# Packed attention and two feed-forward layers on one core: packing with one head per 32 array columns, and another order of work for the first batch

## What was changed

Packing: `packed` now gives each head its own 32 columns of the array and only its own 64 columns of v: 4 products for each chunk instead of 2, 20 for each group. The result of a group is 128 rows of 64 values, and `norm1` writes them twice, side by side, so that transposing and placing stay as they were. This holds for all batches.

First batch:

- `warm` issues plain products of zeros: 8 before the first scores, 6 between them and the transposes.
- VectorE copies group 0's transposes (`copy_t1_first`), ScalarE group 1's. Both groups are packed in a row, then both are transposed.
- `softmax2_first` runs the second softmax in two halves of 288 columns (operations with x2 below), and subtracts the first quarter of M block 0 in its middle and the rest behind it. `first1(0)` waits for one half at a time.
- M block 1 moves into step 0, block 2 into step 1, block 3 into step 8 (it was block 0 and 1 ahead of the loop, 2 and 3 in steps 0 and 1). Blocks 1 and 3 use the side banks.
- GpSimd starts its splits only when both halves of the second softmax are done (`at_first`).
- The loads are issued in another order: the second half of q, the rest of p and k of batch 1 come before most of w_out, and v of batch 1 before its last two parts.

```diff
-        return 2 * (n % 2) if b == 0 else SIDE
+        return n if b == 0 and n in (0, 2) else SIDE
...
-            sp.dma_start(PT[:, 1:B, :, :], packs_in[:, 1:B, :, :]).then_inc(p_in[1], 16)
             load_w_in1(1)
             load_w_in1(2)
+            load_q(0, 1)
+            sp.dma_start(PT[:, 1:B, :, :], packs_in[:, 1:B, :, :]).then_inc(p_in[1], 16)
+            load_k(1)
+            load_w_out(1, w_out1, w_out1_in)
             load_w_in1(3)
-            load_w_out(1, w_out1, w_out1_in)
-            load_q(0, 1)
+            load_v(1)
             load_w_out(2, w_out1, w_out1_in)
             load_w_out(3, w_out1, w_out1_in)
-            load_k(1)
-            load_v(1)
...
+            pool.wait_ge(at_first, 2)
             for i in range(FC):
...
+            def warm(times):
+                for _ in range(times):
+                    nc.tensor.matmul(banks[:, SIDE + 1, 0:P], OS1[:, 0, 0:P], OS1[:, 0, 0:P], start=True, stop=True)
...
                 for c in range(NCK):
-                    for a in range(2):
-                        pr = 2 * g + a
-                        last = nc.tensor.matmul(banks[a * 2 * NP:(a + 1) * 2 * NP, pk_bank(n), 0:P],
-                                                PR1[:, n % 2, c * P + a * 2 * NP:c * P + (a + 1) * 2 * NP],
-                                                V[:, c, pr * P:(pr + 1) * P], start=(c == 0), stop=(c == NCK - 1))
+                    for h in range(PAIRS):
+                        last = nc.tensor.matmul(banks[h * NP:(h + 1) * NP, pk_bank(n), 0:D],
+                                                PR1[:, g, c * P + h * NP:c * P + (h + 1) * NP],
+                                                V[:, c, (PAIRS * g + h) * D:(PAIRS * g + h + 1) * D],
+                                                start=(c == 0), stop=(c == NCK - 1))
...
                 if c == 0:
-                    pe.wait_ge(mb_ready, MT)
+                    pe.wait_ge(mb_ready, 6)
...
                 if b == 0 and m < 2:
-                    m_block(0, 2 + m)
+                    m_block(0, 1 + m)
+                if b == 0 and m == 8:
+                    m_block(0, 3)
...
-                nc.vector.tensor_scalar(PN[:, n % 2, :], banks[:, pk_bank(n), 0:P], sum1[:, n % 2:n % 2 + 1], None,
-                                        ALU.mult).then_inc(pn_done, 1)
+                nc.vector.tensor_scalar(PN[:, n % 2, :].rearrange("p (s d) -> p s d", s=2),
+                                        banks[:, pk_bank(n), 0:D].unsqueeze(1).to_broadcast([P, 2, D]),
+                                        sum1[:, n % 2:n % 2 + 1], None, ALU.mult).then_inc(pn_done, 1)
...
+                for k in range(KM):
+                    nc.vector.transpose(AT_RAW[:, 0, 1, k, :], E2[:, k, :]).then_inc(back2_first, 1)
+                for k in range(KM):
+                    dve.wait_ge(high2_first, k + 1)
+                    nc.vector.tensor_tensor(AT[:, 0, 1, k, :], AT_RAW[:, 0, 1, k, :], read(AT[:, 0, 0, k, :]),
+                                            ALU.subtract).then_inc(at_first, 1)
+                m_first_low(1, NB, mb_ready, 2)
```

More of the change, by code:

```diff
@@ L350, in packed @@
                 b, g = divmod(n, 2)
-                pe.wait_ge(tcopy_done, n + 1)
+                if n == 0:
+                    pe.wait_ge(tcopy_first, 1)
+                else:
+                    pe.wait_ge(tcopy_done, n)
                 if g == 0:
@@ L370, in m_block @@
                     pe.wait_ge(w_in1_in[n], 16)
-                    pe.wait_ge(ppc_ready, 2)
-                    if n >= 2:
-                        pe.wait_ge(mb_ready, 2 * n - 2)
+                    if n == 0:
+                        pe.wait_ge(ppc_ready, 2)
+                    elif n == 1:
+                        pe.wait_ge(turn2_first, 2)
+                    elif n == 3:
+                        pe.wait_ge(s1_act, 2)
+                        pe.wait_ge(s1_dve, 2)
                 elif n == 0:
-                    pe.wait_ge(dve_max2, 4 * b + 1)
+                    pe.wait_ge(dve_max2, 4 * b - 1)
                 else:
@@ L404, in first1 @@
                 if i == 0:
-                    pe.wait_ge(at_ready, w + 1)
-                if u == 0 and f == 0:
+                    wait(pe, at_ready, w)
+                if c == 0:
+                    pe.wait_ge(m_first, 1)
+                if u == 0 and f == (1 if c < 4 else 0):
                     pe.wait_ge(mb_ready, MT * (w // 2) + 2 * n + 2)
@@ L490, in _ @@
             transpose1(1)
[L491 removed]
+            pe.wait_ge(zeroed, 3)
             packed(0)
+            packed(1)
             packed_t(0)
[L494 removed]
             packed_t(1)
@@ L535, in exp2, with exp2_half, high2_half @@
             def exp2(w):
-                act.wait_ge(sub2_done, w + 1)
+                act.wait_ge(sub2_done, w)
                 nc.scalar.activation(E2[:, :, :], E2[:, :, :], ACT.Exp, scale=SCALE).then_inc(exp2_done, 1)
+            def exp2_half(k):
+                act.wait_ge(sub2_first, k + 1)
+                nc.scalar.activation(E2[:, k, :], E2[:, k, :], ACT.Exp, scale=SCALE).then_inc(exp2_first, 1)
+            def high2_half(k):
+                act.wait_ge(back2_first, k + 1)
+                nc.scalar.copy(AT[:, 0, 0, k, :], AT_RAW[:, 0, 1, k, :]).then_inc(high2_first, 1)
             def high2(w):
-                act.wait_ge(back2_done, w + 1)
+                act.wait_ge(back2_done, w)
                 nc.scalar.copy(AT[:, w % 2, 0, :, :], AT_RAW[:, w % 2, 1, :, :]).then_inc(at_high, 1)
@@ L595, in _ @@
                 if b == 0 and m < 2:
-                    m_round(0, 2 + m)
+                    m_round(0, 1 + m)
+                if b == 0 and m == 8:
+                    m_round(0, 3)
                 if b >= 1 and m == 0:
@@ L689, in _, with m_first_low, softmax2_first @@
             wide = lambda ap: ap.unsqueeze(2).to_broadcast([P, KM * TB, NP])
+            def m_first_low(f0, f1, done, by):
+                cols = slice(f0 * P, f1 * P)
+                nc.vector.tensor_tensor(MB[:, 0, 1, :, cols], banks[:, 0:KM, cols], read(MB[:, 0, 0, :, cols]),
+                                        ALU.subtract).then_inc(done, by)
+            def softmax2_first():
+                half = lambda ap, k: ap[:, k * TB:(k + 1) * TB]
+                spread = lambda ap, k: half(ap, k).unsqueeze(2).to_broadcast([P, TB, NP])
+                rows = lambda k: E2[:, k, :].rearrange("p (t j) -> p t j", j=NP)
+                dve.wait_ge(s2_done, 1)
+                for k in range(KM):
+                    nc.vector.transpose(E2[:, k, :], BK[:, k, 0:U1]).then_inc(turn2_first, 1)
+                for k in range(KM):
+                    dve.wait_ge(turn2_first, k + 1)
+                    nc.vector.tensor_reduce(half(max2, k), rows(k), AX.X, ALU.max).then_inc(max2_first, 1)
+                for k in range(KM):
+                    dve.wait_ge(max2_first, k + 1)
+                    nc.vector.tensor_tensor(rows(k), rows(k), spread(max2, k), ALU.subtract).then_inc(sub2_first, 1)
+                dve.wait_ge(m_high, 2)
+                m_first_low(0, 1, m_first, 1)
+                for k in range(KM):
+                    dve.wait_ge(exp2_first, k + 1)
+                    nc.vector.tensor_reduce(half(sum2, k), rows(k), AX.X, ALU.add).then_inc(sum2_first, 1)
+                dve.wait_ge(sum2_first, 2)
+                nc.vector.tensor_scalar(sum2, sum2, EPS, None, ALU.add).then_inc(sum2_first, 1)
+                dve.wait_ge(sum2_first, 3)
+                nc.vector.reciprocal(sum2, sum2).then_inc(sum2_first, 1)
+                dve.wait_ge(sum2_first, 4)
+                for k in range(KM):
+                    nc.vector.tensor_tensor(rows(k), rows(k), spread(sum2, k), ALU.mult).then_inc(norm2_first, 1)
+                for k in range(KM):
+                    dve.wait_ge(norm2_first, k + 1)
+                    nc.vector.transpose(AT_RAW[:, 0, 1, k, :], E2[:, k, :]).then_inc(back2_first, 1)
+                for k in range(KM):
+                    dve.wait_ge(high2_first, k + 1)
+                    nc.vector.tensor_tensor(AT[:, 0, 1, k, :], AT_RAW[:, 0, 1, k, :], read(AT[:, 0, 0, k, :]),
+                                            ALU.subtract).then_inc(at_first, 1)
+                m_first_low(1, NB, mb_ready, 2)
```

62 lines of the change are left out of this document (34 added, 28 removed).

## The program it belongs to

```python
batch, n_heads, seq, head_dim, n_pack = 8, 8, 576, 64, 32
def sm_attn(qq, kk, vv):
    s = scale * np.matmul(qq, kk.transpose(0, 1, 3, 2))
    s = s - np.max(s, axis=-1, keepdims=True)
    a = np.exp(s)
    a = a / (np.sum(a, axis=-1, keepdims=True) + 1e-09)
    return np.matmul(a, vv)
p_packed = sm_attn(p, k, v)
out = sm_attn(q, p_packed, p_packed)
x = out.transpose(0, 2, 1, 3).reshape(4608, 512)
h = x @ w_in;  x = (h - np.tanh(h)) @ w_out               # layer 1, 2048 wide
h = x @ w_in2; return (s * np.maximum(h, 0)**2 + b) @ w_out2   # layer 2, 2048 wide
```

## Baseline

| | |
|---|---|
| runs (3), median | 1521.37 us (1520.62 to 1522.84) |
| the profiled execution | 1520.11 us |
| its span (first to last instruction) | 1518.3 us |
| TensorE busy | 1496.2 us, 99% |
| weight loads of TensorE busy | 1304.0 us, 86% |
| VectorE busy | 641.6 us, 42% |
| ScalarE busy | 611.7 us, 40% |
| GpSimd busy | 158.2 us, 10% |
| chain of waits that ended last | TensorE 98%, VectorE 1% |

### One profiled run, no edit

The page is one execution under the profiler, slowest core; times in us unless marked ns, Lnnn a source line. Parts: engine busy times, 40 slices in busy tenths (PEclk is TensorE's granted clock), DMA queues, the critical chain, the costliest instruction groups (busy, mean ns, idle before and its releaser), DMA issues.

```text
span 1518.3 us, 22663 instructions
## 1 busy us (share of the span) xinstructions
PE 1496.2 (99%) x9504; PEld 1304.0 (86%) x9504; DVE 641.6 (42%) x1202; ACT 611.7 (40%) x1185; POOL 158.2 (10%) x95
## 2 busy tenths in 40 slices
PE   5999999999999999999999999999999999999999
PEld 2999989899998989999888888888888888888887
DVE  5755555555555555565432223232322223232222
ACT  3344344444434444444433333333333334343433
POOL 4600000000000000002930102020100202020000
PEclk9999999999999999999999999999999999999999
DMA  9312121021212101032201001010100101010000
GB/s 354 101 47 79 48 65 62 1 81 46 79 48 65 62 4 46 17 128 99 99 0 56 1 0 56 1 56 1 56 1 3 54 0 56 1 56 0 28 1 28
DMA packets 48885, 75.38 MB, mean 50 GB/s; under 512 B 1936, under 2 KB 26640, under 8 KB 48784
## 3 DMA queue, kind: packets, MB, share of 16 engines
q1 hardware_dynamic: 48784, 73.93, 14.8%
HBM read 55.05 MB, written 18.87 MB: 49 GB/s over the span
## 4 chain that ended last, share of the span: by engine, by line
PE 98%; DVE 1%; DMA 0%; ACT 0%; issue 0%; SPq 0%; DVEq 0%
PE banks L167 31%; PE banks L168 31%; PE banks L169 31%; PE banks L381 2%; PE banks L357 1%; PE banks L396 1%; PE banks L337 1%; PE banks L345 1%; DMA kT<-k_T 0%; DVE m_parts L685 0%; PE banks L365 0%; PE banks L346 0%; DVE g_low L808 0%; DVE probs L716 0%; DVE probs2T_parts L725 0%
## 5 line engine op out<-in xcount | busy, mean ns | idle before, releaser
L167 PE MATMUL banks<-g_high,w_out_parts 128*128 128x288 f32 (+1 forms) x1600 | 534.0, 334 | 0.0
L169 PE MATMUL banks<-g_high,w_out_parts 128*128 128x288 f32 (+1 forms) x1600 | 525.8, 329 | 0.0
L168 PE MATMUL banks<-g_low,w_out_parts 128*128 128x288 f32 (+1 forms) x1600 | 525.6, 329 | 0.0
L167 PEld LDWEIGHTS banks<-g_high,w_out_parts 128*128 128x128 f32 x1600 | 300.2, 188 | 60.8 <-issue 37.2
L169 PEld LDWEIGHTS banks<-g_high,w_out_parts 128*128 128x128 f32 x1600 | 300.5, 188 | 22.6
L168 PEld LDWEIGHTS banks<-g_low,w_out_parts 128*128 128x128 f32 x1600 | 300.3, 188 | 22.5
L841 DVE TENSOR_TENSOR g<-banks,g 128x512 f32<-128x512 f32 x144 | 99.5, 691 | 333.2 <-ACT g L616 333.2
L616 ACT ACTIVATE g<-banks 128x512 f32<-128x512 f32 x144 | 86.1, 598 | 366.4 <-PE banks L169 366.4
L167 PE MATMUL banks<-x_parts,w_in_parts 128*128 128x512 f32 x576 | 224.2, 389 | 0.0
L169 PE MATMUL banks<-x_parts,w_in_parts 128*128 128x512 f32 x576 | 224.1, 389 | 0.0
L168 PE MATMUL banks<-x_parts,w_in_parts 128*128 128x512 f32 x576 | 224.1, 389 | 0.0
(11 more groups left out here) (68 smaller groups left out, 1198.2 us busy)
## 6 DMA issues: line engine op xcount, KB each, us to landing
kT<-k_T SPq DMA_DIRECT2D x16, 576.0 KB, 4.1
qT<-q_T SPq DMA_DIRECT2D x16, 576.0 KB, 6.1
x1T_scratch<-x_store SPq DMA_DIRECT2D x16, 576.0 KB, 3.4
x_raw<-x1T_scratch SPq DMA_DIRECT2D x9, 1024.0 KB, 6.5
v_rows<-v_rows SPq DMA_DIRECT2D x8, 1024.0 KB, 5.5
w_out_raw<-w_out SPq DMA_DIRECT2D x8, 1024.0 KB, 10.1
out_T<-y_store SPq DMA_DIRECT2D x8, 1024.0 KB, 8.6
w_in_rows<-w_in SPq DMA_DIRECT2D x4, 1024.0 KB, 14.5
```

What stands on the lines that cost most here:

```text
L167: nc.tensor.matmul(out, high, rhigh, start=first, stop=False)
L168: nc.tensor.matmul(out, high, rlow, start=False, stop=False)
L169: return nc.tensor.matmul(out, low, rhigh, start=False, stop=last)
```

## Timing with the edit

Faster: a run takes 0.96% less time than it did.

The changed kernel takes 1506.77 us, median of 4 runs (1506.19 to 1507.45), against 1520.99 of the kernel before (4 runs): ratio 0.9904, 95% interval 0.9887 to 0.9922. It is faster, 14.2 us by the medians and 12.8 by the two profiled executions (spans 1505.5 and 1518.3).

What follows compares the result with a forecast made beforehand. TensorE, busy 1496.2 of 1518.3 us, was taken as the bound, without waits from 37.84 us on. The terms -8.1 + 1.1 + 0.4 - 7.4 = -14.0 led to a forecast of 1506.7 us, range 1503 to 1513.

Steps and rivals of the forecast that it cites:

- The packing, -7.4: Seven pairs of groups behind 38 us: four column tiles per slot instead of two gain 1.06 us a pair, 7.4 in all.
- The first rival: Packing: weight loads stand in the way of products, a pair lasts 2.24 us, the kernel 1513.3 us; chance 0.15.
- The fourth: Rival on packing: the four tiles run one after the other, 4.5 us a pair, the kernel 1531 us; chance 0.02.
- the 25 ns: Skill page's least distance between TensorE starts; by it 80 starts take 2.0 us and the pairs gain only 2.8 us.
- The prologue, -8.1: First batch up to the first product with w_out: it starts at 29.7 us for 37.84, bounds -6.5 and -9.5.
- I take the full level from about 7 us on: Prologue: zeros bring TensorE to 2.4 GHz by then, so the second block of first scores takes 0.72 us for 1.21.
- the second rival: Prologue: the clock stays low up to the packing, so the change gives -11.4, 1508.7 us; chance 0.11.
- Part 1: Packing costed by slots: a pair has 20 slots of 64 columns, 1.06 us, plus 0.28 for filling, 1.34 us.
- Steps 0 to 2 keep their make-up: First batch: they take 9.27 us as before, less 0.64 because the second scores no longer precede the first w_out product.
- The M block, +1.1: One M block fewer hides in the softmax and one more stands in TensorE's stream in step 8, costing 1.1 us.
- VectorE's lateness, +0.4: Steps 9 to 14: GpSimd's splits end later and slow VectorE, costing 0.4 us, bounds 0 and 2.5.
- the third rival: Steps 8 to 14: VectorE falls behind and TensorE waits 2.5 us or more, 1509 us; chance 0.05.

Runs made afterwards that it cites:

- GpSimd early: The changed kernel, but GpSimd doesn't wait for the end of the second softmax: 1508.36 us, against 1506.77 of the changed kernel.
- tile-by-tile run: The changed kernel with the packing's two loops swapped, so that each head's five chunks run in a row: 1521.89 us in one run.
- one whose steps begin 3.6 us earlier: The changed kernel plus 20 zeros in the softmax, an earlier M round in step 1 and two more zeros around the first scores: 1503.85 us.
- the last rearrangement of waits: Against the changed kernel with 20 zeros in the softmax (1504.90 us), block 2's M round goes before step 1's high and low parts: 1503.97 us.
- 20 products of zeros: The changed kernel with 20 more products of zeros into bank 3 behind the first M block, while TensorE waits for the second softmax: 1504.90 us.

## Afterwards

### Why the prediction was right, point by point

**The packing, -7.4.** Right: -7.56 (seven times 1.08), by the rate of 0.83 ns a column and pass and 0.28 us of filling, and shown by undoing it (7.4) and by doing it alone (7.8). The first rival (loads in the way) is refuted by the pair's 1.32 us, where it asked for 2.24, with the 80 loads inside it. The fourth (tiles one after the other) is refuted for this loop order alone. The row of the scores that was set against the 25 ns (16 products in 0.72 us) doesn't show by itself how close the starts are. The single records of such scores in the trace of before do: eight tiles start some 7 ns apart.

**The prologue, -8.1.** Right in its mechanism, too large in its size: -6.55 in the profiled execution, at the edge of the bounds, with the first product with w_out at 31.29 us and 31.5 named as the sign of being wrong. The 1.6 us between forecast and profile are these:

- "I take the full level from about 7 us on". In this execution the scores ran at 1.2 GHz (0.49 lost) and the six zeros held the transposes up to 10.48, 0.1 us after their data. This is half of the second rival: the packing was at the full level, the scores not.
- 0.3 us came from the first keys, which landed later (5.57 for 5.25).
- 0.28 us came back, by an error: for the first batch the prediction counts the filling for each of the two groups (1.6 us), though its own Part 1 counts it once for a pair. The two took 1.32.
- From the second softmax's start to the first product of step 0 it took 6.2 us for 5.9. The softmax as a whole was sized well, 6.4 us for the 6.25 forecast, with halves worth 2.0 us and GpSimd's wait 0.9.
- "Steps 0 to 2 keep their make-up", with 0.64 less: from the first product of step 0 to the first with w_out it took 9.24 us, not 8.6. The second scores did leave the path, but the last M round ended 9.1 us after the first product of step 0 where it had ended 8.5 us after it. Up to the second low part VectorE keeps its distances (6.70 us from the first product of step 0 in both). Then this low part takes 1.19 us for 0.52, and the last round stands behind it. Before, and with the change:

```profile
34.19 1.29 POOL L291 TENSOR_TENSOR w_out_parts<-w_out_raw,w_out_parts 128x512 fp32r<-128x512 f32 x1
35.27 0.52 DVE L808 TENSOR_TENSOR g_low<-g,g_high 128x288 fp32r<-128x288 f32 x1 [0.50 <-ACT g_high L591]
```

```profile
28.34 1.29 POOL L298 TENSOR_TENSOR w_out_parts<-w_out_raw,w_out_parts 128x512 fp32r<-128x512 f32 x1
28.75 1.19 DVE L888 TENSOR_TENSOR g_low<-g,g_high 128x288 fp32r<-128x288 f32 x1 [0.50 <-ACT g_high L629]
```

Before, the low part started 0.2 us from the end of an operation of GpSimd; now it starts with 0.9 us of one to come. That this is what lengthens it fits the run with GpSimd early, where two such operations of VectorE doubled, but no run shifts GpSimd against this low part alone.

In an execution in which the full level comes early the prologue should be near its forecast. An estimate from the tile-by-tile run, whose scores ran at 2.4 GHz: its first product with w_out at 32.26, less the 1.9 us by which its packing is longer (3.27 for 1.37), is 30.4, or -7.5.

The moves in SyncE's queue cost nothing that shows: behind the first scores TensorE waits for no load.

**The M block, +1.1, and VectorE's lateness, +0.4.** The rest of the span is 6.3 us shorter, where 7.56 less an M block of 1.1 is 6.45: the lateness cost 0.2 or nothing. TensorE had no wait in steps 10 to 14, so the third rival didn't happen; it shows as 0.3 to 0.4 us in two other kernels, one with GpSimd early, one whose steps begin 3.6 us earlier.

**The sum.** -14.0 was forecast, -12.8 is the difference of the profiled executions, -14.2 that of the medians. The forecast's hit on the median owes something to chance: the profiled execution of before was its fastest (1520.11), the one of after the second slowest of four (1507.28). From the profiles alone the sum gives 1506.1 where 1507.3 was measured.

### What to carry to other kernels

Price small products by slots, a slot being the passes that run side by side in different tiles. In this kernel, with neighbours in different column tiles, a slot cost its columns once for all tiles, loads included, so narrower tiles paid as the columns shrank with them (128 to 64). With neighbours in the same tile they didn't. Where only a prologue is exposed, look at what TensorE does while it waits: zeros in a free bank held the clock and gave more than the last rearrangement of waits did. And an order on the helping engines should put first what TensorE waits for next, not what comes first in the step.

### What the runs showed that I had not expected

- Swapping two loops around the same 80 passes takes a pair from 1.32 to 3.30 us, neither the 4.6 of one pass after the other nor under 3.
- Whether the first scores, at 5 to 8 us, run at 1.2 or 2.4 GHz differs between executions of nearly the same prologue (0.72 us for the second block in five profiles with zeros ahead, 1.21 in three), by 0.5 to 0.8 us up to the second scores. The traces' records of the clock say the same: the full level begins between 3.9 and 6.9 us in the five, between 10.0 and 10.3 in the three, though the zeros start at 1.05 us in all eight. Without the zeros it begins at 13.0, before the change at 15.0.
- 20 products of zeros that compute nothing gain 1.9 us, 0.6 more than expected.
